# Linear attention and two feed-forward layers on one core: the same work without engine loops, in wider feed-forward blocks and two-chunk attention jobs

**Profiler page.** The page is one execution under the profiler, slowest core; times in us unless marked ns, Lnnn a source line. Parts: engine busy times, 40 slices in busy tenths (PEclk is TensorE's granted clock), DMA queues, the critical chain, the costliest instruction groups (busy, mean ns, idle before and its releaser), DMA issues.

```text
span 998.0 us, 16323 instructions
## 1 busy us (share of the span) xinstructions
PE 970.7 (97%) x5808; PEld 933.5 (94%) x5808; DVE 609.0 (61%) x1191; ACT 320.8 (32%) x649; POOL 78.6 (8%) x66
## 2 busy tenths in 40 slices
PE   4889999999999999999999999999999999999998
PEld 3579999989999999999999999999999999999998
DVE  8986575775875765766754366545454545454543
ACT  1222232232322322322323553333333333333332
POOL 4560000000000000000000463000000000000000
PEclk9989999999999999999999999999999999999999
DMA  7642211212112122112100232000100010000000
GB/s 201 206 147 67 67 58 39 61 59 66 52 42 63 59 66 65 40 52 66 55 12 8 87 124 75 25 25 1 47 24 24 0 47 24 24 0 25 1 25 25
DMA packets 19171, 53.68 MB, mean 54 GB/s; under 512 B 2976, under 2 KB 10528, under 8 KB 19104
## 3 DMA queue, kind: packets, MB, share of 16 engines
q1 hardware_dynamic: 16800, 40.20, 13.3%
q0 software_dynamic: 2304, 12.58, 3.9%
HBM read 38.62 MB, written 9.44 MB: 48 GB/s over the span
## 4 chain that ended last, share of the span: by engine, by line
PE 93%; DVE 4%; issue 1%; DMA 1%; ACT 0%; SPq 0%; DVEq 0%; ACTq 0%
PE h_ps L691 15%; PE o_ps L707 13%; PE h_ps L692 13%; PE o_ps L709 13%; PE o_ps L708 13%; PE h_ps L693 13%; PE s_ps L622 5%; PE y_ps L664 3%; PE y_ps L656 2%; PE turn_ps L640 1%; PE turn_ps L631 1%; PE o_ps L728 1%; DVE running L421 1%; DVE q_k_decay L428 1%; DVE g_lo L540 0%
## 5 line engine op out<-in xcount | busy, mean ns | idle before, releaser
L691 PE MATMUL h_ps<-x_hi,w_hi 128*128 128x384 f32 x768 | 267.2, 348 | 1.9 <-DVE x_lo L521 1.9
L692 PE MATMUL h_ps<-x_lo,w_hi 128*128 128x384 f32 x768 | 257.9, 336 | 0.0
L707 PE MATMUL o_ps<-g_hi,w_hi 128*128 128x384 f32 x768 | 256.9, 334 | 1.1 <-DVE g_lo L540 0.7
L693 PE MATMUL h_ps<-x_hi,w_lo 128*128 128x384 f32 x768 | 257.8, 336 | 0.0
L709 PE MATMUL o_ps<-g_hi,w_lo 128*128 128x384 f32 x768 | 256.8, 334 | 0.0
L708 PE MATMUL o_ps<-g_lo,w_hi 128*128 128x384 f32 x768 | 256.5, 334 | 0.0
L371 ACT CAST g_hi<-g 128x384 fp32r<-128x384 f32 x256 | 131.8, 515 | 227.0 <-DVE g L534 227.0
L534 DVE TENSOR_TENSOR g<-h_ps,act_part 128x384 f32<-128x384 f32 x256 | 142.5, 557 | 101.0 <-ACT act_part L363 94.7
L540 DVE TENSOR_TENSOR g_lo<-g,g_hi 128x384 fp32r<-128x384 f32 x256 | 145.0, 567 | 90.1 <-ACT g_hi L371 90.1
L691 PEld LDWEIGHTS h_ps<-x_hi,w_hi 128*128 128x128 f32 x768 | 144.6, 188 | 14.7 <-issue 5.4
L707 PEld LDWEIGHTS o_ps<-g_hi,w_hi 128*128 128x128 f32 x768 | 144.3, 188 | 2.0 <-issue 2.0
(11 more groups left out here) (49 smaller groups left out, 521.8 us busy)
## 6 DMA issues: line engine op xcount, KB each, us to landing
q_k_decay<-qkd SPq DMA_DIRECT2D x32, 506.6 KB, 4.0
w_raw<-w_layers POOLq DMA_DIRECT2D x16, 768.0 KB, 4.6
v_t<-v_pairs SPq DMA_DIRECT2D x32, 144.0 KB, 3.9
x_mid<-y_out SPq DMA_DIRECT2D x8, 576.0 KB, 3.0
x_raw<-x_mid SPq DMA_DIRECT2D x8, 576.0 KB, 4.0
out<-y_out SPq DMA_DIRECT2D x7, 576.0 KB, 2.8
x_raw<-y_pair SPq DMA_DIRECT2D x48, 72.0 KB, 2.1
x_raw<-y_pair SPq DMA_DIRECT2D x16, 48.0 KB, 2.0
```

The source lines that it names most:

```text
L691: mm(ps, w_hi[:, m, cols], x_hi[:, q, toks], start=(k == 0), stop=False)
L692: mm(ps, w_hi[:, m, cols], x_lo[:, q, toks], start=False, stop=False)
L693: last = mm(ps, w_lo[:, m, cols], x_hi[:, q, toks], start=False, stop=(k == KT - 1))
L707: mm(ps, w_hi[:, m, cols], g_hi[:, s, :], start=(m == 0), stop=False)
```

**Old kernel.**

- time, median of 3 runs: 999.39 us (999.15 to 1001.06)
- span of the profiled execution: 998.0 us
- TensorE matmuls busy: 970.7 us (97%), x5808
- TensorE weight loads busy: 933.5 us (94%)
- VectorE busy: 609.0 us (61%)
- ScalarE busy: 320.8 us (32%)
- GpSimd busy: 78.6 us (8%)
- mean granted TensorE clock: 0.994

**Computes.**

```python
def _attn_ref(q, k, v, alpha):            # q, k, v, alpha: (4, 8, 768, 48)
    state = np.zeros((B, H, D, D)); y = np.zeros_like(q)
    for t in range(S):
        state = alpha[:, :, t, :, None] * state + np.einsum('bhd,bhe->bhde', k[:, :, t], v[:, :, t])
        y[:, :, t] = np.einsum('bhd,bhde->bhe', q[:, :, t], state)
    return y

# x = attention output, 3072 tokens x 384; then two layers, w_in 384 x 2048, w_out 2048 x 384
h = x @ w_in;  g = np.maximum(0.01 * h, h);                          x = g @ w_out     # layer 1
h = x @ w_in;  g = np.where(h > 0, h, np.exp(np.minimum(h, 0)) - 1); x = g @ w_out     # layer 2
```

**Change tried.** All engine loops are gone. Feed-forward blocks are units of 256 tokens: 1, 2, 2, 2, 2, 2, 1 units in the first layer, six times 2 in the second, so most matmuls have 512 columns. An attention job is two pairs over one unit (2 chunks), 24 jobs, three slots apart; two of them stand ahead of the first feed-forward product. Score matmuls and value matmuls alternate between the two heads of a pair, and the two heads' scores go to two banks of PSUM. In layer 1 ScalarE makes g and its high part directly from h with a leaky ReLU each, and VectorE's max is left out there. Three buffer sets of q, k, decay and v replace four; x_raw and y_out are single; the state products of two pairs are single instructions; GpSimd scales q and k of the first two jobs and casts 12 of the first layer's 16 weight steps (before: 4).

```diff
-H_BANKS = 2
-G_SLOTS = 4
+G_SLOTS = 3
+UNIT = 2
+UT = UNIT * P
+GROUPS = 2 * UNIT
+NB = 3
+FIRST_LAYER = (1, 2, 2, 2, 2, 2, 1)
+SECOND_LAYER = (2, 2, 2, 2, 2, 2)
+SPACING = 3
...
+    JOB_SLOT = {}
+    for blk in range(1, ONES):
+        _, first, n = BLOCKS[blk]
+        for i in range(2 * n):
+            JOB_SLOT[2 * first + i] = STEPS * (blk - 1) + SPACING * i
+    FIRST_JOBS = 2 * FIRST_LAYER[0]
...
+                if layer_of(j) == 0:
+                    nc.scalar.activation(g[:, s, 0:n], h_ps[s][:, 0:n], ACT.Prelu, alpha=SLOPE).then_inc(g_ready, 1)
                 else:
...
+                if layer_of(j) == 0:
+                    nc.scalar.activation(g_hi[:, j % G_SLOTS, 0:n], h_ps[s][:, 0:n], ACT.Prelu,
+                                         alpha=SLOPE).then_inc(g_hi_ready, 1)
...
+            for slot in range(SLOTS):
+                if slot + 3 in SLOT_JOB and SLOT_JOB[slot + 3] > 2:
+                    scan_decay(SLOT_JOB[slot + 3])
+                if slot + 2 in SLOT_JOB and SLOT_JOB[slot + 2] > 2:
+                    invert(SLOT_JOB[slot + 2], 0)
+                if slot + 1 in SLOT_JOB and SLOT_JOB[slot + 1] > 2:
+                    invert(SLOT_JOB[slot + 1], 1)
+                    join_heads(SLOT_JOB[slot + 1])
+                    scale(SLOT_JOB[slot + 1])
+                if slot + 1 < SLOTS:
+                    make_low(slot + 1)
+                if slot in SLOT_JOB:
+                    mask_scores(SLOT_JOB[slot])
+                if slot - 1 in SLOT_JOB:
+                    carry_state(SLOT_JOB[slot - 1])
+                for blk, i, k in SPLIT_AT.get(slot, ()):
+                    split_x(blk, i, k)
+                j = slot + LAG
+                if j < SLOTS and layer_of(j) == 1:
+                    make_g(j)
...
+            def score(d):
+
+                a, qt, kt = banks(d)[2], q_of(d), k_of(d)
+                pe.wait_ge(prepared, 4 * (d + 1))
...
+                for i in range(GROUPS):
+                    cols = slice(i * P, (i + 1) * P)
+                    for head in range(2):
+                        rows = slice(head * ROW_B, head * ROW_B + DH)
+                        last = mm(banks(d)[head][:, cols], kt[rows, cols], qt[rows, cols], start=True, stop=True)
                 last.then_inc(scores_ready, 1)
...
+                for i in range(GROUPS):
+                    cols = slice(i * P, (i + 1) * P)
+                    for head in range(2):
+
+                        end = ROW_B if i % UNIT < first_chunk and head == 0 else head * ROW_B + DH
+                        at = (2 * i + head) * DH
+                        last = mm(a[head * ROW_B:end, cols], v_t[:, d % NB, at:at + end - head * ROW_B],
                                   scores[:, head, cols], start=False, stop=True, skip_group_check=True)
                 last.then_inc(y_ready, 1)
...
+            warm_up(6)
             for j in range(LAG):
-                first_product(0, j, 0)
...
+                first_product(j)
+            for slot in range(SLOTS):
+                if slot in SLOT_JOB:
+                    score(SLOT_JOB[slot])
+                if slot - 1 in SLOT_JOB:
+                    update_states(SLOT_JOB[slot - 1])
+                if slot - 2 in SLOT_JOB:
+                    attend(SLOT_JOB[slot - 2])
+                if slot + LAG < SLOTS:
+                    first_product(slot + LAG)
+                second_product(slot)
```

More of the change, by code:

```diff
@@ L53, in feed_forward_on_attention, with layer_of, width, block_of @@
     KT = DM // P
[L54 to L66, removed]
-    CAST_LAG = 2
-    x_mid = nc.dram_tensor("x_mid", [2 * BATCH, P, KT * TOK], F32).ap()
+    TOKENS = 2 * BATCH * HTOK
+    UNITS = TOKENS // UT
+    PER_BATCH = UNITS // BATCH
+    JOBS = 2 * UNITS
+    MAXT = 2 * UT
+    QK = 2 * UT
+    SCAN = GROUPS * 2 * SEG
+    assert PAIRS == 4 and UNITS == PER_BATCH * BATCH and sum(FIRST_LAYER) == sum(SECOND_LAYER) == UNITS
+    assert LAYERS == 2 and 2 * UNIT * PER_BATCH // 2 == 2 * HC
+    ACT_CASTS = (4, 12)
+    CAST_LAG = 2
+    IDENT_MADE, MASKS_MADE = 2, 8
+    MOVES = 5
+    BLOCKS = []
+    for layer, sizes in enumerate((FIRST_LAYER, SECOND_LAYER)):
+        first = 0
+        for n in sizes:
+            BLOCKS.append((layer, first, n))
+            first += n
+    ONES = len(FIRST_LAYER)
+    SLOTS = STEPS * len(BLOCKS)
+    def layer_of(j):
+        return BLOCKS[j // STEPS][0]
+    def width(j):
+        return BLOCKS[j // STEPS][2] * UT
+    JOB_SLOT = {}
[4 more added lines that the diff above has]
+    FIRST_JOBS = 2 * FIRST_LAYER[0]
+    SLOT_JOB = {slot: d for d, slot in JOB_SLOT.items()}
+    assert FIRST_JOBS == 2
+    def block_of(unit):
+        return next(i for i, (layer, first, n) in enumerate(BLOCKS) if first <= unit < first + n)
     def pieces(head):
@@ L78, in pieces, with split_count @@
         return found
[L80 to L84, removed]
+    for half in range(2):
+        assert MOVES == sum(len(pieces(4 * half + i)) for i in range(4))
+    SPLITS_BEFORE, count = [], 0
+    for layer, _, n in BLOCKS:
+        SPLITS_BEFORE.append(count)
+        count += KT * (n if layer == 0 else 1)
+    def split_count(blk, k):
+        layer, _, n = BLOCKS[blk]
+        return SPLITS_BEFORE[blk] + (KT * (n - 1) if layer == 0 else 0) + k + 1
+    SPLIT_AT = {}
+    for blk, (layer, first, n) in enumerate(BLOCKS):
+        if blk == 0:
+            continue
+        for k in range(KT):
+            for i in range(n if layer == 0 else 1):
+                if layer == 0:
+                    slot = JOB_SLOT[2 * (first + i) + (1 if k else 0)] + 4
+                else:
+                    slot = STEPS * (blk - 1) + (4, 8, 12)[k]
+                SPLIT_AT.setdefault(slot, []).append((blk, i, k))
+    for found in SPLIT_AT.values():
+        found.sort()
+    x_mid = nc.dram_tensor("x_mid", [P, KT, TOKENS], F32).ap()
     with ExitStack() as ctx:
@@ L119, in feed_forward_on_attention @@
[L119 to L125, removed]
+        x_raw = sb("x_raw", [P, KT, MAXT])
+        x_hi = sb("x_hi", [P, 2, KT, MAXT], F32R)
+        x_lo = sb("x_lo", [P, 2, KT, MAXT], F32R)
+        part = sb("part", [P, 2, MAXT])
@@ new lines, in feed_forward_on_attention @@
+        own_head = sb("own_head", [ROWS, 2])
+        head_decay = sb("head_decay", [ROWS, 2, GROUPS, 2])
+        causal = sb("causal", [P, P], I32)
+        ident = sb("ident", [ROWS, ROWS])
+        scores = sb("scores", [P, 2, QK])
+        k_turned = sb("k_turned", [P, GROUPS * ROWS])
+        state_in = sb("state_in", [ROWS, 2, UNIT, 2 * ROW_B])
+        state = sb("state", [ROWS, PAIRS, 2 * DH])
+        y_pair = sb("y_pair", [ROWS, 2, QK])
+        h_ps = [bank(f"h_ps{i}") for i in range(2)]
@@ L126, in feed_forward_on_attention @@
         o_ps = [bank(f"o_ps{i}") for i in range(KT)]
-        s_ps = bank("s_ps")
-        y_ps = bank("y_ps")
-        turn_ps = bank("turn_ps")
+        s_ps = [bank(f"s_ps{i}") for i in range(2)]
+        a_ps = bank("a_ps")
         masks_ready = sem("masks_ready")
@@ L181, in stages_at, with pairs_of, place, loads @@
[L181 to L187, removed]
+        def pairs_of(d):
+            return 2 * (d % 2)
+        def place(d):
+            return (d // 2) // PER_BATCH, (d // 2) % PER_BATCH
+        def loads(d):
+            return 2 if place(d)[1] == 1 else 1
+        def load_count(d, per):
+            return 16 * per * sum(loads(e) for e in range(d % NB, d + 1, NB))
@@ new lines, in last_unit, with turned_groups, steps_after, out_parts @@
+        def last_unit(d):
+            return place(d)[1] == PER_BATCH - 1
+        def turned_groups(d):
+            return [(u, c) for u in range(2) for c in range(UNIT) if not (last_unit(d) and c == UNIT - 1)]
+        def steps_after(d):
+            return sum((2, 4, 3)[place(e)[1]] for e in range(d + 1))
+        def out_parts(blk):
+            _, first, n = BLOCKS[blk]
+            found, t = [], first * UT
+            while t < (first + n) * UT:
+                m = min((first + n) * UT - t, HTOK - t % HTOK)
+                found.append((t // HTOK, t % HTOK, t - first * UT, m))
+                t += m
+            return found
@@ L191, in _, with stored_count @@
+        def stored_count(blk):
+            return 16 * sum(1 if BLOCKS[b][0] == 0 else len(out_parts(b)) for b in range(blk))
         @block.sync
         def _(sp):
[L193 to L214, removed]
@@ L231, in _ @@
[L231 to L245, removed]
@@ new lines, in load_values @@
+            def load_values(d):
+                ab, s = place(d)
+                u0, nb = pairs_of(d), d % NB
+                parts = {0: ((0, 0, 2, 0),), 1: ((0, HC - 1, 1, 0), (1, 0, 1, 1)), 2: ((1, 1, 2, 0),)}[s]
+                wait(sp, y_ready, d - NB + 1)
+                for hf, c0, n, at in parts:
+                    src = v_pairs[ab, hf * PAIRS + u0:hf * PAIRS + u0 + 2].rearrange("u p c -> p u c")
+                    to = v_t[:, nb, :].rearrange("p (u c) -> p u c", u=2)
```

(262 more changed lines are left out.)

551 lines of the change are left out of this document (233 added, 318 removed).

**Forecast.** The prediction took TensorE to bound the kernel. From 999 us it took 13 (feed-forward), 18 (start), 25 (alternation) and 2 (switches, loops), gave back 6, making 947 us, and added 8 for waits: 955 us, range 930 to 982 us.

**Outcome.** Run time went down by 5.4%.

The changed kernel takes 946.12 us (median of 4 runs, 944.54 to 949.19) against 999.85 us (median of 4, 999.15 to 1001.06) of the kernel before, timed beside it: a ratio of 0.9456, 95% interval 0.9433 to 0.9479, or 53.7 us less. The profiled execution has a span of 947.4 us, against 998.0 us. It was the slowest of the four of the changed kernel, so the spans lie 50.6 us apart and the medians 53.7 us.

What follows compares the result with a forecast made beforehand.

Steps and rivals of the forecast that it cites:

- Alternating heads: 25 us less: Attention on TensorE: overlapping heads save a third of the scores' 55 us and a fifth of the values' 34 us.
- switches and loops: Whole kernel: fewer switches and no loops give 1 to 2 us, entered in the sum as 2 us less.
- The start takes 18 us off, 6 us come back: First feed-forward matmul waits until about 35 us, not 53.2 us; 6 us return as attention moves into the stream.
- Feed-forward: 13 us less: Feed-forward matmuls on TensorE: fewer, mostly wider ones take 784 us in place of 797 us.
- wrong reading: Feed-forward: 173 ns is the weight load's pace; 512 columns cost 213 to 216 ns, 256 columns still 173 ns.
- its other reading: Feed-forward: 13 ns come on top of every stream; 226 and 120 ns a matmul give 785 us.
- Waits at the ends of blocks: 8 us: Ends of feed-forward blocks, where x arrives one slot ahead of use: 8 us added for waits.
- strongest way to slower: Alternation gains nothing and TensorE waits on VectorE some 3 us at each of 22 jobs: 1,030 us; slower given 0.07.
- ScalarE's leaky ReLU is off the path: First layer: VectorE loses the max and gains nothing, so stays off the path; ScalarE has room; no time given.

**Why the prediction was right in its total, and where its steps failed.**

**The main cause.** 946.12 us was measured against a forecast of 955 us. The gain of 53.7 us (0.9456, 0.9433 to 0.9479) comes for the most part from attention on TensorE: 45.0 of the 50.6 us between the profiled spans. The largest single part is the alternation of the two heads, by which neighbouring small matmuls belong to different heads: with the score and the value matmuls put back head by head the same kernel took 970.81 us, 24.7 us more (undone alone: 957.82 us for scores, 956.15 us for values). The trace shows the overlap: score matmuls of one head start 0.11 us apart, those of two heads in pairs every 0.11 us. The Trainium skill, TensorE: Matmul & The Clock Gate, Part 3, "The mechanism", says that matmuls on different row or column strips of the array run at the same time with starts about 4 ns apart; the trace agrees on the overlap, and here the two of a pair start 6 to 8 ns apart. For the scores the PSUM bank changes with the strip, and no run parts the two; the values alternate within one tile.

**"Alternating heads: 25 us less" was mis-sized as a term for attention.** TensorE's time on attention, from the start of each matmul to the start of the next, fell by 45.0 us, from 144.1 to 99.1 us. The forecast of the overlap itself was close in its sum (24.7 us measured), with some luck in its parts: 18 us were forecast for the scores and 7 us for the values, and undone alone they cost 11.7 and 10.0 us. What the forecast left out, beyond 1 to 2 us for switches and loops, is the number of groups: by the spacing of the starts every change between attention's matmuls and others costs a group of scores some 0.2 us (an estimate; no run changed the groups alone), and scores now come in 24 groups of 16 records in place of 64 groups of 6. With both alternations undone the scores still take 41.1 us, 16.1 us less than before; the turned keys, state updates and state products fell by another 6.4 us.

**"The start takes 18 us off, 6 us come back" failed.** The forecast put two jobs of attention in place of four pairs ahead of the first feed-forward matmul, 18 us less, and gave 6 us back for attention that moves behind it. The first feed-forward matmul does start early, at 31.1 us and not at 53.2 us, as about 35 us was forecast. But TensorE stops after three matmuls. Timeline of the kernel after, with idle time and what ended it in brackets:

```profile
31.08 0.36 PE L772 MATMUL h_ps<-x_hi,w_hi 128*128 128x256 f32 x1 [1.42 <-DVE x_lo L630]
31.28 0.28 PE L773 MATMUL h_ps<-x_lo,w_hi 128*128 128x256 f32 x1
31.40 0.28 PE L774 MATMUL h_ps<-x_hi,w_lo 128*128 128x256 f32 x1
41.31 0.58 PE L772 MATMUL h_ps<-x_hi,w_hi 128*128 128x256 f32 x1 [9.64 <-DVE x_lo L630]
...
49.85 1.01 PE L714 MATMUL a_ps<-ident,q_k_decay 112*128 112x112 f32 x4 [3.33 <-DVE q_k_decay L569]
```

SyncE's queue over that time, kernel after:

```profile
23.64 3.18 SPq L317 DMA_DIRECT2D x_raw<-y_pair  x5
26.86 1.10 SPq L286 DMA_DIRECT2D q_k_decay<-qkd  x2
28.01 2.31 SPq L293 DMA_DIRECT2D q_k_decay<-qkd  x4
30.37 0.97 SPq L304 DMA_DIRECT2D v_t<-v_pairs  x2
31.38 3.06 SPq L317 DMA_DIRECT2D x_raw<-y_pair  x5
```

The move of the second half of x, the first layer's input, stands behind 4.5 us of issues for later loads and lands at 39.2 us. It explains this one wait and not the loss: with both moves issued first, the wait for x fell from 12.5 to 6.4 us and the kernel took 946.89 us, no less, for other waits that end on VectorE grew. Up to 75 us TensorE's idle time rose from 20.8 to 22.8 us, and that of warm-up matmuls from 13.5 to 14.9 us: 3.4 us lost where 12 us net were forecast. The trace suggests why, and no run shows it: the forecast summed the chain of two jobs and forgot that the third and fourth, which used to be prepared behind a long start, have to follow at once, on a VectorE busy for 22.68 of the 25 us from 50 us on. What would shorten the start wasn't tried further and stays open.

**"Feed-forward: 13 us less" held, on the wrong reading.** The intervals fell by 10.8 us; the 864 matmuls fewer should give 13.4 us at 225.7 and 119.5 ns, and the rest is likely the lower clock of the start (a mean of 0.80 granted up to 75 us, 0.93 before) and the changes between groups. The forecast read the 173 ns of a matmul of 384 columns as the pace of a weight load that 512 columns would hide and 256 would not go below. It is the columns at 2.4 GHz plus 13 ns, which the forecast had as its other reading: 119.5, 173 and 225.7 ns for 256, 384 and 512 columns. With the second layer in blocks of 256 tokens the kernel took 972.15 us; a floor of 173 ns would have made it some 1,150 us. That both readings gave the same term was luck of these widths, since two narrow blocks made up under one what 512 columns gained.

**"Waits at the ends of blocks: 8 us" was too much.** From 75 us on TensorE is idle for 0.23, 2.06 and 0.53 us until its last matmul, 2.8 us in all, and before it was 2.4 us. So the forecast's strongest way to slower, waits of 3 us at each of 22 jobs, did not come; its own terms also make more than the 1,030 us forecast for it: 947 us, the 25 us of alternation and 66 us of waits are 1,038 us. The loops' own price, forecast with fewer switches at 1 to 2 us, was at most three idle rows of 0.71, 0.34 and 0.67 us before, in which TensorE waited for nothing that the profile shows. Behind the last matmul 5.4 us pass, against 4.0 us before, which the forecast had not counted.

**ScalarE's leaky ReLU is off the path**, as forecast. It took work from VectorE (273.1 to 226.3 us busy between 100 and 500 us), but TensorE was busy for 398.2 us of that stretch before and for 399.8 us after, so it could not have shortened more than the 1.8 us that TensorE stood idle there. It was not run alone.

So the total came out near by luck, for errors that cancel: attention gave 20 us more than forecast and the waits in the stream, loops and block ends together, cost 6 us less; against that the start gave 15 us less, feed-forward 2 us less, and the end of the kernel took 1 us more.

**What to carry to other kernels.**

Order small matmuls so that neighbours lie on different row strips (with different PSUM banks) or different column strips: the loop order alone was worth 25 of 946 us here, and the same instructions were issued. Then gather them into few long groups, since each group of scores pays about 0.2 us at its edges here, by the spacing of the starts. No run tried one PSUM bank for both heads' scores. When a start is shortened, sum the work of the jobs right behind it as well, on the engine that prepares them; taking away most of the one longest wait there gave nothing here, as other waits on that engine grew.

**What the runs showed of the hardware that was not expected.**

An fp32r matmul of 128 rows with a new weight load each time costs a fixed 13 ns on top of its columns at 2.4 GHz, from 256 to 512 columns (119.5, 173, 225.7 ns). At the lower clock the fixed part doesn't show: 0.32 us from start to start for 384 columns before (58.54 to 58.86 us), and 0.21 us for 256 in the kernel after:

```profile
44.83 0.41 PE L774 MATMUL h_ps<-x_hi,w_lo 128*128 128x256 f32 x1
45.04 0.41 PE L772 MATMUL h_ps<-x_hi,w_hi 128*128 128x256 f32 x1
```

The Trainium skill, TensorE: Matmul & The Clock Gate, Part 1, "Wait — 56ns, not 53.3ns?", tells of the same pattern with about 2.5 ns; here 13 ns is measured, and it decides.

VectorE's short operations at the start take up to five times as long while GpSimd works. First VectorE, then GpSimd, kernel after:

```profile
30.11 0.37 DVE L627 CAST x_hi<-x_raw 128x256 fp32r<-128x256 f32 x1 [1.57 <-DMA x_raw<-y_pair]
...
41.18 1.90 DVE L627 CAST x_hi<-x_raw 128x256 fp32r<-128x256 f32 x1
43.11 0.42 DVE L630 TENSOR_TENSOR x_lo<-x_raw,x_hi 128x256 fp32r<-128x256 f32 x1
```

```profile
41.06 1.87 POOL L388 TENSOR_TENSOR w_lo<-w_raw,w_hi 128x768 fp32r<-128x768 f32 x1
```

The same cast took 0.37 us at 30.1 us; at 41.2 us it starts just behind GpSimd's subtract and ends just behind it, at 43.08 against 42.93 us. The Trainium skill, SBUF — State Buffer, "Who interferes with whom", says that the two share a port pair that one instruction holds for its whole length, and the trace agrees. GpSimd is busy for 23.15 us of the 25 us from 25 us on. That this contention is what makes the start slow is likely, not shown: no run took GpSimd's work away.
